# Start of an attention and mixture-of-experts kernel: order of the constants, of the first loads, and length of the warming

**Trace summary.** The page is one execution under the profiler, slowest core; times in us unless marked ns, Lnnn a source line. Parts: engine busy times, 40 slices in busy tenths (PEclk is TensorE's granted clock), DMA queues, the critical chain, the costliest instruction groups (busy, mean ns, idle before and its releaser), DMA issues.

```text
span 716.2 us, 12393 instructions
## 1 busy us (share of the span) xinstructions
PE 701.9 (98%) x3599; PEld 573.7 (80%) x3600; DVE 359.7 (50%) x831; ACT 221.6 (31%) x503; POOL 441.7 (62%) x249
## 2 busy tenths in 40 slices
PE   7999999999999999999999999999999999999995
PEld 6777788888888888888878788888888888888884
DVE  4777532222344223442266656556665566566553
ACT  6999632221521214312251212112211211221121
POOL 6988899000004000049659969979994999966473
PEclk8999999999999999999999999999999999999998
DMA  8742368000002000034183588687886887767567
GB/s 278 290 149 98 113 213 330 1 1 0 1 1 117 1 0 0 0 121 186 59 308 112 183 272 271 236 266 257 262 270 231 279 274 257 259 202 223 190 219 251
DMA packets 69824, 121.48 MB, mean 170 GB/s; under 512 B 8225, under 2 KB 35489, under 8 KB 69281
## 3 DMA queue, kind: packets, MB, share of 16 engines
q1 hardware_dynamic: 27984, 63.92, 26.5%
q10 hardware_dynamic: 37968, 44.58, 18.0%
q0 software_dynamic: 3840, 12.59, 5.2%
HBM read 81.74 MB, written 39.32 MB: 169 GB/s over the span
## 4 chain that ended last, share of the span: by engine, by line
PE 91%; DMA 3%; POOL 2%; DVE 1%; ACT 1%; issue 1%; ACTq 0%; POOLq 0%; DVEq 0%
PE bank L1676 22%; PE bank L1708 20%; PE bank L1536 18%; PE bank L1586 18%; PE bank L1489 4%; PE bank L1480 4%; PE bank L1462 3%; DMA gathered_b<-sorted_y,arena 1%; POOL gathered_b L765 1%; PE bank L1609 1%; DMA hid_lanes<-hid_by_lane 1%; DMA sorted_y<-ys 1%; DVE bank L1266 1%; PE bank L1602 0%; ACT arena L815 0%
## 5 line engine op out<-in xcount | busy, mean ns | idle before, releaser
L689 POOL TENSOR_TENSOR ring<-ring_raw,ring 128x2048 fp32r<-128x2048 f32 x32 | 147.8, 4618 | 2.5
L735 POOL DMA_INDIRECT sorted_x<-y_rows,arena x24 | 23.6, 981 | 188.7 <-DVEq L1205 182.3
L1708 PE MATMUL bank<-ring,hidT_hi 128*128 (+1 forms) x448 | 138.3, 390 | 1.3 <-DVE hidT_lo L1287 1.3
L687 POOL TENSOR_TENSOR ring<-ring_raw,ones 128x2048 fp32r<-128x2048 f32 x32 | 115.3, 3604 | 30.2 <-DMA ring_raw<-in_moe_w 30.1
L1676 PE MATMUL bank<-ring,xsT_hi 128*128 (+1 forms) x496 | 133.2, 390 | 0.1
L1586 PE MATMUL bank<-gated_hi,w_out_sb 128*128 128x512 f32 x384 | 118.4, 390 | 0.0
L1676 PEld LDWEIGHTS bank<-ring,xsT_hi 128*128 128x128 f32 x496 | 92.7, 188 | 19.5 <-issue 0.5
L1708 PEld LDWEIGHTS bank<-ring,hidT_hi 128*128 128x128 f32 x448 | 83.9, 188 | 18.8 <-issue 1.5
L1125 DVE TENSOR_TENSOR bank<-bank,arena 128x512 f32<-128x512 f32 x48 | 33.6, 700 | 127.5 <-ACT arena L872 126.2
L1708 PE MATMUL bank<-ring,hidT_lo 128*128 (+1 forms) x224 | 87.2, 389 | 0.0
L1586 PEld LDWEIGHTS bank<-gated_hi,w_out_sb 128*128 128x128 f32 x384 | 71.9, 188 | 14.8
(11 more groups left out here) (209 smaller groups left out, 992.3 us busy)
## 6 DMA issues: line engine op xcount, KB each, us to landing
ring_raw<-in_moe_w SPq DMA_DIRECT2D x48, 512.0 KB, 5.6
hid_by_lane<-hid ACTq DMA_DIRECT2D x28, 512.0 KB
hid_lanes<-hid_by_lane ACTq DMA_DIRECT2D x28, 512.0 KB
ring_raw<-in_moe_w SPq DMA_DIRECT2D x8, 1024.0 KB, 8.4
sorted_y<-ys ACTq DMA_DIRECT2D x31, 256.0 KB
xs<-sorted_x ACTq DMA_DIRECT2D x100, 64.0 KB
sorted_y<-zeros SPq DMA_DIRECT2D x1, 4864.0 KB, 25.8
arena<-in_k SPq DMA_DIRECT2D x8, 520.0 KB, 4.5
```

Source lines behind the costliest of these rows:

```text
L687: pool.tensor_tensor(hi, raw, one_like(raw), ALU.mult).then_inc(rounded, 1)
L689: ins = pool.tensor_tensor(lo, raw, hi.bitcast(F32), ALU.subtract)
L1708: last = pe.matmul(bank[into][:, :], x[:, c * P:(c + 1) * P], ring[:, bass.ds(at * 2 * WE + (w + CH * FE + c * DM), DM)], start=c == 0 and ...
```

**Old kernel.**

| what | us |
|---|---|
| time, median of 3 runs | 717.31 (716.14 to 717.66) |
| profiled execution, its own time | 717.92 |
| its span in the profile | 716.2 |
| TensorE (PE) busy | 701.9 (98%) |
| GpSimd (POOL) busy | 441.7 (62%) |
| VectorE (DVE) busy | 359.7 (50%) |
| ScalarE (ACT) busy | 221.6 (31%) |

**Task.**

```python
# attention, B=2, H=8, S=768, D=64, 4 sinks, window 128
scores = (q @ k.T) / sqrt(D)
keep = (pos_k < n_sink) | ((0 <= pos_q - pos_k) & (pos_q - pos_k < window))
a = exp(where(keep, scores, -1e9) - max);  a /= a.sum(-1) + 1e-9
x = a @ v                                    # -> (1536, 512)
# dense layer, d_ff 2048
h = x @ w_in;  x = (h - tanh(h)) @ w_out
# 8 experts, top 2 by noisy logits, expert width 1024
logits = x @ w_gate + log1p(exp(x @ w_noise)) * noise
for e in experts: out[rows of e] += gate * (relu(x @ w1[e]) @ w2[e])
```

**Modification.** GpSimd writes `ones` and the masks first, then the first pair's row sums and probabilities (buffer 0), the zeroed sinks of the values, `ident`, the second pair's buffers, and `before`, `zeros` and `carry` after those. Three new semaphores tell the users apart: `masks_ready`, `sums_ready`, `first_qk`. The first pair's queries and keys are loaded in two parts, the first 256 columns of each (tiles 0 and 1) and the rest. The first half of w_in is issued ahead of the values. Four warming matmuls instead of eight. TensorE no longer waits for `ident` ahead of the scores, but ahead of the first transposes.

```diff
--- before.py
+++ after.py
@@ -31,7 +31,7 @@
 AX = mybir.AxisListType
 P = 128
 BANK = 512
-WARM = 8
+WARM = 4
 MASKED = -1.0e30
 HIGHEST = 3.0e38
 EPS = 1.0e-9
@@ -372,6 +372,9 @@
         sorted_y = nc.dram_tensor("sorted_y", (TILES * P, DM), F32, kind="Internal").ap()
 
         consts_ready = sem("consts_ready")
+        masks_ready = sem("masks_ready")
+        sums_ready = sem("sums_ready")
+        first_qk = sem("first_qk")
         pool_step = sem("pool_step")
         sinks_zeroed = sem("sinks_zeroed")
         qk_loaded = [sem(f"qk_loaded{b}") for b in range(2)]
@@ -513,23 +516,26 @@
                     sp.dma_start(v_sink[p % 2][SK * j:SK * j + n_sink, j, :], v[p, 0:n_sink, 0, :]
                                  ).then_inc(v_loaded[p % 2], 16)
 
-            load_qk(0)
+            for rows, src in ((qT, q), (kT, k)):
+                sp.dma_start(rows[0][:, 0:WIN], src[0, :, 0:WIN]).then_inc(first_qk, 16)
+            for rows, src in ((qT, q), (kT, k)):
+                sp.dma_start(rows[0][:, WIN:], src[0, :, WIN:]).then_inc(qk_loaded[0], 16)
             load_qk(1)
+            w_in_view = w_in.rearrange("(c p) (h f) -> p h c f", p=P, h=2)
+            w_out_view = w_out.rearrange("(f p) n -> p f n", p=P)
+
+            def load_w_in(half):
+                sp.dma_start(w_in_raw[:, half, :, :], w_in_view[:, half, :, :]).then_inc(w_in_loaded[half], 16)
+
+            def load_w_out(g):
+                lo, hi = W_OUT_GROUPS[g]
+                sp.dma_start(w_out_raw[:, lo:hi, 1, :], w_out_view[:, lo:hi, :]).then_inc(w_out_loaded[g], 16)
+
+            load_w_in(0)
 
             sp.wait_ge(sinks_zeroed, 2)
             load_v(0)
             load_v(1)
-            w_in_view = w_in.rearrange("(c p) (h f) -> p h c f", p=P, h=2)
-            w_out_view = w_out.rearrange("(f p) n -> p f n", p=P)
-
-            def load_w_in(half):
-                sp.dma_start(w_in_raw[:, half, :, :], w_in_view[:, half, :, :]).then_inc(w_in_loaded[half], 16)
-
-            def load_w_out(g):
-                lo, hi = W_OUT_GROUPS[g]
-                sp.dma_start(w_out_raw[:, lo:hi, 1, :], w_out_view[:, lo:hi, :]).then_inc(w_out_loaded[g], 16)
-
-            load_w_in(0)
             sp.dma_start(w_route[:, :, 0:E], w_gate.rearrange("(c p) e -> p c e", p=P)).then_inc(route_loaded, 16)
             sp.dma_start(w_route[:, :, E:2 * E], w_noise.rearrange("(c p) e -> p c e", p=P)).then_inc(route_loaded, 16)
             for blk in range(NBLK):
@@ -558,7 +564,7 @@
             sp.wait_ge(attn_dve, 2 * PAIRS)
             load_w_out(3)
 
-            sp.wait_ge(consts_ready, 1)
+            sp.wait_ge(consts_ready, 3)
             sp.dma_start(sorted_x.rearrange("(e r) n -> r e n", e=E)[0:P, :, :],
                          zeros[:, None, :].to_broadcast([P, E, DM])).then_inc(zero_filled, 16)
 
@@ -638,37 +644,40 @@
 
         @block.gpsimd
         def _(pool):
-            pool.memset(zeros[:, :], 0.0).then_inc(consts_ready, 1)
-            pool.memset(ident[:, :], 0.0).then_inc(pool_step, 1)
             pool.memset(ones[:, :], 1.0).then_inc(pool_step, 1)
             pool.memset(mask_far[:, :], 0.0).then_inc(pool_step, 1)
-            pool.memset(carry[:, 0, :], 0.0).then_inc(pool_step, 1)
+
+            pool.wait_ge(pool_step, 2)
+            pool.affine_select(out=mask_far[:, W0:W0 + WIN], in_=mask_far[:, W0:W0 + WIN], compare_op=ALU.is_gt, fill=MASKED,
+                               base=window - P, pattern=[[1, WIN]], channel_multiplier=-1).then_inc(pool_step, 1)
+            pool.wait_ge(pool_step, 3)
+            pool.affine_select(out=mask_far[:, W0:W0 + WIN], in_=mask_far[:, W0:W0 + WIN], compare_op=ALU.is_ge, fill=MASKED,
+                               base=P, pattern=[[-1, WIN]], channel_multiplier=1).then_inc(masks_ready, 1)
+            pool.wait_ge(masks_ready, 1)
+            pool.tensor_copy(mask_one[:, :], mask_far[:, W0:W0 + WIN]).then_inc(pool_step, 1)
+            pool.tensor_copy(mask_zero[:, :], mask_far[:, W0 + P:W0 + WIN]).then_inc(pool_step, 1)
+            pool.wait_ge(pool_step, 5)
+
+            pool.memset(mask_one[:, 0:n_sink], 0.0).then_inc(masks_ready, 1)
+            pool.memset(mask_zero[:, 0:n_sink], 0.0).then_inc(masks_ready, 1)
+
+            pool.memset(row_sum[0][:, :, :], EPS).then_inc(sums_ready, 1)
+            pool.memset(probs[0][:, 0, :, W0:W0 + P], 0.0).then_inc(sums_ready, 1)
             for b in range(2):
                 pool.memset(v_sink[b][:, :, :], 0.0).then_inc(sinks_zeroed, 1)
-            pool.wait_ge(pool_step, 4)
+            pool.memset(ident[:, :], 0.0).then_inc(pool_step, 1)
+            pool.wait_ge(pool_step, 6)
             pool.affine_select(out=ident[:, :], in_=ident[:, :], compare_op=ALU.not_equal, fill=1.0, base=0,
                                pattern=[[-1, P]], channel_multiplier=1).then_inc(consts_ready, 1)
+            pool.memset(row_sum[1][:, :, :], EPS).then_inc(sums_ready, 1)
+            pool.memset(probs[1][:, 0, :, W0:W0 + P], 0.0).then_inc(sums_ready, 1)
+            for b in range(2):
+                pool.memset(sink_probs[b][:, :, :, :], 0.0).then_inc(sinks_zeroed, 1)
 
             pool.affine_select(out=before[:, :], in_=ones[:, :], compare_op=ALU.is_gt, fill=0.0, base=0,
                                pattern=[[1, P]], channel_multiplier=-1).then_inc(consts_ready, 1)
-
-            pool.affine_select(out=mask_far[:, W0:W0 + WIN], in_=mask_far[:, W0:W0 + WIN], compare_op=ALU.is_gt, fill=MASKED,
-                               base=window - P, pattern=[[1, WIN]], channel_multiplier=-1).then_inc(pool_step, 1)
-            pool.wait_ge(pool_step, 5)
-            pool.affine_select(out=mask_far[:, W0:W0 + WIN], in_=mask_far[:, W0:W0 + WIN], compare_op=ALU.is_ge, fill=MASKED,
-                               base=P, pattern=[[-1, WIN]], channel_multiplier=1).then_inc(consts_ready, 1)
-            pool.wait_ge(consts_ready, 4)
-            pool.tensor_copy(mask_one[:, :], mask_far[:, W0:W0 + WIN]).then_inc(pool_step, 1)
-            pool.tensor_copy(mask_zero[:, :], mask_far[:, W0 + P:W0 + WIN]).then_inc(pool_step, 1)
-            pool.wait_ge(pool_step, 7)
-
-            pool.memset(mask_one[:, 0:n_sink], 0.0).then_inc(consts_ready, 1)
-            pool.memset(mask_zero[:, 0:n_sink], 0.0).then_inc(consts_ready, 1)
-
-            for b in range(2):
-                pool.memset(row_sum[b][:, :, :], EPS).then_inc(consts_ready, 1)
-                pool.memset(probs[b][:, 0, :, W0:W0 + P], 0.0).then_inc(consts_ready, 1)
-                pool.memset(sink_probs[b][:, :, :, :], 0.0).then_inc(sinks_zeroed, 1)
+            pool.memset(zeros[:, :], 0.0).then_inc(consts_ready, 1)
+            pool.memset(carry[:, 0, :], 0.0).then_inc(consts_ready, 1)
             pool.memset(w_route[:, :, 2 * E:SK], 0.0).then_inc(consts_ready, 1)
             pool.iota(iota_e[:, :], pattern=[[1, E]], base=0, channel_multiplier=0,
                       allow_small_or_imprecise_dtypes=True).then_inc(consts_ready, 1)
@@ -806,7 +815,7 @@
                 b, r = p % 2, (QT * p + i) % 3
                 if u == 0 and i == 0:
                     if p < 2:
-                        act.wait_ge(consts_ready, 10)
+                        act.wait_ge(sums_ready, 2 * (p + 1))
                     else:
 
                         act.wait_ge(turned, 6 * (p - 1))
@@ -831,7 +840,7 @@
                 act.wait_ge(attn_ready, 2 * p + half + 1)
                 act.copy(attended(xT_hi, p, half), attn_bank[half][:, 0:HALF_S]).then_inc(attn_act, 1)
 
-            act.wait_ge(pool_step, 2)
+            act.wait_ge(pool_step, 1)
             act.activation(exp_warm[:, :], ones[:, 0:1], ACT.Exp)
             for p in range(PAIRS):
                 exps(p, 0, 0)
@@ -1057,7 +1066,7 @@
                 at, w = cols(i)
                 m = (mask_zero, mask_one, mask_far)[min(i, 2)]
                 if at_tile == 0:
-                    dve.wait_ge(consts_ready, 6)
+                    dve.wait_ge(masks_ready, 3)
                 if at_tile >= 3:
 
                     dve.wait_ge(exp_done, 2 * (at_tile - 3) + u + 1)
@@ -1226,7 +1235,7 @@
                     attn_out(PAIRS - 1, fc)
             block_out(0)
             dve.wait_ge(route_loaded, ROUTE_LOADS)
-            dve.wait_ge(consts_ready, 14)
+            dve.wait_ge(consts_ready, 8)
 
             dve.sem_inc(ranks_read, 1)
             with dve.Fori(1, NBLK) as blk:
@@ -1451,7 +1460,9 @@
         def _(pe):
             def score(p, i):
                 b, at_tile = p % 2, QT * p + i
-                if i == 0:
+                if at_tile == 0:
+                    pe.wait_ge(first_qk, 32)
+                elif i == 0 or at_tile == 2:
                     pe.wait_ge(qk_loaded[b], 32 * (p // 2 + 1))
                 at, w = cols(i)
                 for u in range(2):
@@ -1464,6 +1475,8 @@
 
             def turn_probs(p, g):
                 b = p % 2
+                if p == 0 and g == 0:
+                    pe.wait_ge(consts_ready, 1)
```

(14 more changed lines are left out.)

**After the run.** New time over old: 0.9970, so close to no change.

| what | before | changed |
|---|---|---|
| time, median of 10 runs each | 716.45 us (714.41 to 717.66) | 714.40 us (713.50 to 714.82) |
| ratio, 95% interval | | 0.9970 (0.9957 to 0.9982) |
| profiled execution, its own time / span | 717.92 / 716.2 | 714.82 / 713.1 |

2.05 us less, where 1.4 were forecast. The two profiles differ by 3.1 us, so part of that is the spread of single executions. The two profiled executions of the changed kernel (714.82 and, later, 714.62 us) are among the slowest of its sixteen, which go down to 713.44 us; how the start of the faster ones looks was not recorded.

A forecast was written before the change was run, and what follows sets the result against it. The prediction took the kernel to be bound by a start-up chain to the first transposes at 12.79 us, then by TensorE. 717.3 minus 1.4 there gave 715.9 us, range 714.5 to 717.4.

The forecast's parts named there:

- What bounds the start: First exponential: gated by GpSimd's late row sums and probabilities and by the first keys; both move, 6.40 to near 4.8 us.
- The rest lands near 5.7, so the third tile gives back 0.2 or 0.3: Second part of first queries and keys: lands near 5.7 us, costing 0.2 or 0.3 of the 1.6 us lead.
- Net 1.4 us at the first transposes: First transposes, at 12.79 us before: come 1.4 us earlier, the whole gain counted.
- it only moves, so I count nothing: TensorE's half clock, about 11.75 to 18.6 us: the thin stretch ahead of the fall stays as thin; counted as nothing.
- The rival that I held strongest: Half the warming drops the clock under first scores; 3 us more TensorE work at half rate, 718.5 us; no own chance.
- Shorter warming takes nothing off the chain; it ends long before the scores: Warming matmuls at the start: halving them gains nothing, as they end long before the first scores at 5.38 us.
- The sum: Whole kernel: 717.3 minus 1.4 is 715.9 us, range 714.5 to 717.4; faster by over 0.2% given 0.46.

The follow-up runs named there:

- changed, loads whole: The changed kernel with the first pair's queries and keys loaded whole again instead of in two parts: 714.94 us, ratio 0.9985.

**Why the time fell by 2.05 us, and why the prediction was wrong.**

**The main cause.** The change takes four warming matmuls, which are 16 instructions, off TensorE's program (4561 before, 4546 after, with one more wait). These 16 instructions, not the earlier masks, loads or scores, made most of the measured gain, and the runs point to the length of the program rather than to the warming work. The old kernel with only the four matmuls taken away took 714.51 us (ratio 0.9981); the changed kernel with 16 idle instructions put in, 715.92 us (0.9995); the changed kernel with its four matmuls back, 715.47 us (0.9996). Three series of 12 runs with 4561 or 4562 instructions (the old kernel, the changed one with eight matmuls, the changed one with idle instructions) were above 716 us 19 times in 36; all series with 4545 or 4546 instructions, 5 times in 40. The other runs of the old kernel, taken beside these, were above it 40 times in 62. In the first pair of profiles the lead of the changed kernel is 0.2 us up to 399 us; then the first read of the tile `hid_lanes` in the experts comes 2 us late in the old kernel, TensorE waits 1.28 us, and the lead is 1.66 us. The rest of the 3.1 us comes behind a store that took 4.73 us near the end.

The cleanest of these is the changed kernel with its four matmuls back: its start is as fast as the change's (first transposes at 12.63 against 12.62 us, third pair's scores at 22.05 against 22.09), so in its profile the loss lies behind the start. The two others also move the start. The 16 idle instructions put the warming off by 2.2 us, of which 0.3 us were left at the third pair's scores. In the old kernel with four matmuls the clock came up at 11.2 us and stayed up, which made it about 1.0 us faster by the third pair's scores (21.19 against 22.20); that run alone cannot tell length from clock. And the two profiles of the changed kernel show a lead of at most 0.24 us at these scores, but they are of slow executions (714.82 and 714.62 us, where others took 713.5). So part of its gain may be an earlier clock in executions that were not profiled; no run excludes it.

**How.** The program comes from memory in 16 KB blocks, and the page counts their queue as a share of the same sixteen engines that move the data. Taken from the trace's records of transfers, for the first read of `hid_lanes`, in us behind its issue:

| kernel | TensorE's program | block of the program fetched at | 15 of 16 parts there | last part there |
|---|---|---|---|---|
| before | 4561 | 1.94 | 3.55 | 5.56 |
| before, second profile | 4561 | 3.02 | 3.48 | 3.53 |
| changed, 8 warming | 4562 | 2.00 | 3.60 | 5.09 |
| changed, 16 idle | 4562 | 0.18 | 4.25 | 4.33 |
| changed | 4546 | 2.90 | 3.39 | 3.52 |
| changed, second profile | 4546 | 3.11 | 3.57 | 3.59 |
| changed, loads whole | 4545 | 3.13 | 3.53 | 3.66 |
| before, 4 warming | 4545 | 3.15 | 3.60 | 3.67 |

The page's list of queues says the same for 401.0 to 401.6 us. In the kernel before:
```profile
q10 hardware_dynamic: 76, 0.24, 97.8%
q8 instruction: 1, 0.02, 14.4%
```
in the changed kernel:
```profile
q10 hardware_dynamic: 60, 0.25, 100.6%
```
Where the block falls into the middle of this read (two profiles), one of sixteen parts comes 1.5 to 2.0 us after the others, and VectorE and then TensorE wait for it. With 16 idle instructions the block fell right behind the issue, the issue took 1.48 us instead of 0.44, and all sixteen parts came some 0.7 us late. With the short program it fell near 3 us behind the issue in all four profiles, and no part was late; with the long one at 0.18, 1.94, 2.00 and 3.02. The store of a result tile near 685 us shows the same: block 2.35 and 2.38 us behind the issue in the two slow profiles, last part there at 4.73 and 4.82 us; block at 3.6 us or later in the other six, last part at 2.5 to 2.7. By the Trainium skill, page "Runtime: NRT & Kernel Launch", section "Instruction fetch mechanics", an engine's instruction memory is refilled in 16 KiB blocks of 256 instructions by a queue of its own, and the cost is mostly hidden; the block size agrees with this trace (17 packets of 16 KB), and the cost was not hidden in the profiles in which a late part stands beside a block. That the meeting of block and transfer makes the late part is not shown: it rests on these two places in eight profiles, which agree, and was not produced on purpose. Against a plain rule speaks that parts come late without a block too (with 16 idle instructions the read issued at 588.5 us had fifteen parts there after 4.60 us and the last after 6.23, and no block fell into it), and that a block does not always do it (in the kernel before, the read issued at 687.0 us had one 1.90 us behind its issue, fifteen parts there after 4.96 us and the last after 5.48). Why the same program meets it in one execution and not in the next stays open.

**Step by step.**

*What bounds the start: right as far as it went.* GpSimd's constants and the first keys both gated the first exponential, and both moved. Forecast about 4.8 us for the first exponential, measured 4.79, against 6.40 in the old kernel.

*"The rest lands near 5.7, so the third tile gives back 0.2 or 0.3": wrong.* This is the first step of the sum that failed. The prediction let the second part of the first queries and keys hold up the third tile only a little. It released TensorE at 6.08, and at the low clock (durations as said below) 1.27 us passed from there to the third tile's first mask, where the old kernel had needed 0.62 us from its first score (128 columns instead of 260) to its first mask. The third tile gave back 1.26 us of the first exponential's 1.61 us lead. The early first tiles were worth nothing in these profiles: with eight matmuls in the changed kernel the first exponential came 1.35 us later (6.14) and the first transposes at the same 12.63 us.

*"Net 1.4 us at the first transposes": wrong, 0.17 us (12.62 against 12.79).* In the second profiles of the two kernels it was nothing (12.70 against 12.66). And a larger lead would have been cut a little later by something that the prediction never looked at: the third pair's queries and keys. SyncE issues them only after the routing noise has gone into its queue. In the old kernel with four warming matmuls, where the clock was up from 11.2 us, the chain of waits is:
```profile
13.50 2.26 SPq L536
...
16.35 4.79 DMA arena<-in_k
...
21.19 0.93 PE bank L1462 x8
```
In the changed kernel with 16 idle instructions it is (w_in stands ahead in the queue, but whether that delays them is not shown: they were issued at 17.14 us here, and at 16.04 us in the changed kernel's second profile):
```profile
14.15 2.40 SPq L543
...
17.14 5.19 DMA arena<-in_k
...
22.38 0.93 PE bank L1474 x8
```
These scores stood at 22.33 us in the old kernel and cannot start before the keys are there, at 21.14 and 22.33 us in these two profiles. A lead of 1.0 or 1.1 us passed in the first, none in the second; the forecast 1.4 us would have been cut in both.

*The clock: "it only moves, so I count nothing": the size was right in the two profiles of the changed kernel, and by luck.* The clock was at its lower level from 11.75 to 18.6 us in the old kernel and from the start to 15.7 us in the changed one (to 18.2 in its second profile). (In the changed kernel the record of the clock starts at 15.7 us; ahead of it the durations tell the level: eight transposes took 1.94 us at 12.62 and 1.07 us at 19.49.) The Trainium skill, page "TensorE: Matmul & The Clock Gate", section "What's actually happening", calls the throttled state the default, which activity releases; the long matmuls at the start agree. The rival that I held strongest, half the warming leaves a low clock under the first scores and costs 3 us of TensorE, came about in its first half: the clock had not come up yet. It took the third tile's lead, but no 3 us: from the first transposes to the first products passed 7.94 us, against 8.01 in the old kernel. In the old kernel with four matmuls the clock came up at 11.2 us and did not fall again, and there the start was about 1.0 us faster. So an earlier clock was worth 1.0 us in that profile, a term that the prediction put at nothing.

*"Shorter warming takes nothing off the chain; it ends long before the scores": wrong, and the miss of the case.* In the kernel before, the eight matmuls ended at 5.26 us, 0.12 us ahead of the first scores at 5.38:
```profile
1.68 3.58 PE L1545 MATMUL bank<-ones 128*128 128x128 f32 x16 [1.68 <-POOL ones L643]
```
In the changed kernel with eight of them the first scores stood at 4.79 us instead of 3.43, right behind the warming. The four matmuls less were worth nothing at the first transposes, but the kernel was 1.1 to 1.8 us faster for them (714.40 and 713.67 against 715.47), by what they moved behind the start. The prediction judged them by when they end, and not by what else 16 instructions fewer move.

*The sum.* 1.4 us were forecast and 2.05 measured, in the right direction but for the wrong reason: in the profiles some 0.2 us or nothing came from where the 1.4 were to come from, and the time fell just under the lower end of the range. Whether earlier masks, split loads and earlier w_in are worth anything cannot be told: with the long program (eight matmuls) they gave a ratio of 0.9996 (0.9982 to 1.0009) to the old kernel, and with the short one (four) 0.9970 and 0.9963 against 0.9981 (0.9966 to 0.9995) without them.

**What to carry to other kernels.**

Before a difference of a few tenths of a per cent is put down to the part that was changed, find the landmark at which the two traces part: here they ran 0.2 us apart for 399 us and parted at a transfer that nobody had touched. A change of an engine's instruction count is a change in itself, since it moves where the blocks of its program begin; the control is the same number of idle instructions put back, and it costs one run. Look in its trace whether the idle instructions moved anything else: here they put the warming off by 2.2 us. Compare the starts too, as the four matmuls changed both the length of the program and the clock. A lead at the start is worth only what the next load in the queue lets through, so look one pair further than the first wait that goes away.

**What the runs showed of the hardware that was not expected.**

- Sixteen instructions more on TensorE that only count up a semaphore moved the median of a 715 us kernel by 1.5 to 2.3 us (715.92 against 714.40 and 713.67); they put the warming off by 2.2 us, and 0.3 us of that was left at 22 us.
- A 16 KB block of program in the middle of a 512 KB read came with one of its sixteen parts 1.5 to 2.0 us late; the other fifteen were on time (3.5 to 3.6 us). That was so in two profiles; with the block 0.18 us behind the issue, all sixteen were some 0.7 us late.
- The column of the granted clock shows 1.00 ahead of the first record of the clock, where matmuls ran at the lower level: eight transposes in 1.94 us against 1.07 us.
